# Clustered attention and two mixer layers on one core: AV products spread over three tiles, and the transposes of avT moved ahead of the next scores

**Profiler page.** One profiled execution on the slowest core, in us unless ns is written; L12 is line 12 of the kernel. 1 busy time (PEld: TensorE's weight loads), 2 busy tenths in 40 slices (PEclk: granted clock), 3 DMA queues, 4 the chain that ended last, 5 costly groups with the idle time before them and its releaser, 6 DMA issues.

```text
span 759.9 us, 12519 instructions
## 1 busy us (share of the span) xinstructions
PE 748.9 (99%) x4187; PEld 675.9 (89%) x4187; DVE 553.7 (73%) x865; ACT 387.0 (51%) x708; POOL 267.3 (35%) x280
## 2 busy tenths in 40 slices
PE   7989999999999999999999999999999999999998
PEld 7979999999999889888898889988988989889986
DVE  4788999999999777676677555556955556975554
ACT  4678888888888655343363222344440354423410
POOL 1352332233577523312565212235461244423000
PEclk9999999999999999999999999999999999999999
DMA  9824553444534013422111122111211111341002
GB/s 300 196 68 129 154 125 99 119 114 105 128 92 120 1 57 116 138 91 71 56 56 56 24 75 69 56 56 56 83 29 56 55 57 56 102 148 56 28 29 83
DMA packets 64043, 66.65 MB, mean 88 GB/s; under 512 B 6400, under 2 KB 53824, under 8 KB 64000
## 3 DMA queue, kind: packets, MB, share of 16 engines
q1 hardware_dynamic: 63856, 66.05, 30.5%
q10 hardware_dynamic: 144, 0.03, 0.0%
HBM read 42.27 MB, written 4.72 MB: 62 GB/s over the span
## 4 chain that ended last, share of the span: by engine, by line
PE 94%; DVE 3%; ACT 1%; POOL 1%; issue 1%; DMA 0%; DVEq 0%; ACTq 0%
PE bank L1271 30%; PE bank L1249 25%; PE back L799 8%; PE back L813 4%; PE front L717 4%; PE back L815 4%; PE front L720 4%; PE bank L1175 2%; PE bank L1190 2%; PE bank L1221 2%; PE front L741 2%; PE back L824 1%; PE bank L1201 1%; PE back L777 1%; PE bank L1144 1%
## 5 line engine op out<-in xcount | busy, mean ns | idle before, releaser
L1411 ACT ACTIVATE qT_hi<-h 128x768 fp32r<-128x768 f32 x52 | 44.0, 846 | 221.8 <-DVE h L1608 168.6
L1271 PE MATMUL bank<-w_hi,kT_hi 128*128 128x512 f32 x336 | 133.2, 396 | 0.0
L1271 PE MATMUL bank<-w_lo,qT_hi 128*128 128x512 f32 x336 | 132.6, 395 | 0.0
L1271 PE MATMUL bank<-w_hi,qT_hi 128*128 128x512 f32 x336 | 131.5, 391 | 0.2 <-DVE w_lo L1591 0.2
L1249 PE MATMUL bank<-bc_lo,a_hi 128*128 128x384 f32 x364 | 122.5, 337 | 0.0
L1249 PE MATMUL bank<-bc_hi,a_hi 128*128 128x384 f32 x364 | 122.4, 336 | 0.0
L1249 PE MATMUL bank<-bc_hi,a_lo 128*128 128x384 f32 x364 | 121.8, 335 | 0.0
L1608 DVE TENSOR_TENSOR h<-bank,h 128x384 f32<-128x384 f32 x130 | 69.5, 551 | 53.5 <-PE bank L1249 53.4
L1083 POOL TENSOR_TENSOR a_raw<-a_raw 128x256 f32<-128x256 f32 x26 | 23.6, 908 | 235.0 <-DMA a_raw<-in_moe_w_ch_dram 235.0
L1596 DVE SCALAR_TENSOR_TENSOR kT_hi<-h,qT_hi 128x768 fp32r<-128x768 f32 x52 | 63.9, 1229 | 54.7 <-ACT qT_hi L1411 54.5
L655 DVE TENSOR_TENSOR pT_lo<-back,pT_hi 128x384 fp32r<-128x384 f32 x192 | 97.9, 551 | 5.4 <-ACT pT_hi L552 2.7
(11 more groups left out here) (172 smaller groups left out, 1404.3 us busy)
## 6 DMA issues: line engine op xcount, KB each, us to landing
a_raw<-in_moe_w_ch_dram SPq DMA_DIRECT2D x56, 256.0 KB, 3.2
w_raw<-in_moe_w_ch_dram SPq DMA_DIRECT2D x56, 256.0 KB, 2.7
Q<-qT_hi SPq DMA_DIRECT2D x64, 96.0 KB, 2.2
K<-kT_hi SPq DMA_DIRECT2D x64, 96.0 KB, 2.2
q_raw<-in_q_dram SPq DMA_DIRECT2D x8, 384.0 KB, 6.5
k_raw<-in_k_dram SPq DMA_DIRECT2D x8, 384.0 KB, 7.7
Q<-qT_lo SPq DMA_DIRECT2D x32, 96.0 KB, 2.1
K<-kT_lo SPq DMA_DIRECT2D x32, 96.0 KB, 2.1
```

Of the source, the lines that this page charges most:

```text
L1271: last = nc.tensor.matmul(acc[k][:, :], y[hs_at(n)][:, e, k * P:(k + 1) * P], w[n % 2][:, e, :], start=(start and i == 0), stop=(stop and ...
L1411: nc.scalar.activation(hs_hi[0][:, e, :], h[:, e, :], ACT.Relu).then_inc(hs_hi_made, 1)
```

**Starting point.**

- time, median of 3: 763.26 us
- the profiled execution: 762.05 us, its span 759.9 us
- PE busy: 748.9 us (99%)
- DVE busy: 553.7 us (73%)
- ACT busy: 387.0 us (51%)
- POOL busy: 267.3 us (35%)
- in 100 to 150 us: PE, DVE, ACT busy: 50.00, 47.39, 42.35 us
- granted TensorE clock: 1.00 in every stretch

**Task.**

```python
# q, k, v: (2, 8, 768, 64) f32; centroids: (8, 16, 64)
q_assign = argmax(einsum('bhsd,hcd->bhsc', q_n, c_n), -1)      # likewise k_assign
mask     = q_assign[:, :, :, None] == k_assign[:, :, None, :]
scores   = where(mask, q @ k.T / sqrt(D), -1e9)
attn     = exp(scores - max(scores, -1))
attn     = attn / (sum(attn, -1) + 1e-9)
x        = attn @ v                                            # (2, 768, 512)
u        = x + (x.T @ U @ V).T
x        = u + relu(u @ w_ch1) @ w_ch2                         # first mixer, width 2048
u        = x + (relu(x.T @ w_tok1) @ w_tok2).T
out      = u + relu(u @ v_ch1) @ v_ch2                         # second mixer, width 1536
```

**Patch.**

`AV` part 0 now runs in the group's first tile behind `T`, part 1 in the second tile and part 2 in the third, each of these ahead of `T`. `F` of the group before runs at the end of the third tile, behind its `T` and so ahead of the next tile's `S`; it ran behind that `S`. On ScalarE `fin` stands ahead of `exp(t + 1)` instead of behind it. In the last pair the `F` of the last group but one moves into the loop in the same manner.

```diff
@@ pair_steps
         G, part = t // GT, t % GT
         if t + 2 < TPP or not last:
             steps.append(("S", t + 2, 0))
-        if part == 0 and not (first and G < 2):
-            steps.append(("F", G - 2, 0))
-
-        before, after = {0: ([], []), 1: ([0], [1]), 2: ([2], [])}[part]
-        if first and G == 0:
-            before, after = [], []
-        elif first and t == GT + 1:
-            before, after = [], [0, 1]
-        steps += [("AV", G - 1, p) for p in before] + [("T", t, 0)] + [("AV", G - 1, p) for p in after]
+        running = not (first and G == 0)
+        if running and part > 0:
+            steps.append(("AV", G - 1, part))
+        steps.append(("T", t, 0))
+        if running and part == 0:
+            steps.append(("AV", G - 1, part))
+        if running and part == GT - 1:
+            steps.append(("F", G - 1, 0))
         if last and t == TPP - 2:
             steps.append(("MIX", 0, 0))
     if last:
-        steps += [("F", GPP - 2, 0), ("MIX", 1, 0)] + [("AV", GPP - 1, part) for part in range(AV_PARTS)]
+        steps += [("MIX", 1, 0)] + [("AV", GPP - 1, part) for part in range(AV_PARTS)]
         steps += [("MIX", 2, 0), ("F", GPP - 1, 0)]
     return steps
@@ scalar, body
                 for t in range(TPP):
+                    if t % GT == 0 and not (first_pair and t // GT < 2):
+                        fin(t // GT - 2)
                     if t + 1 < TPP or not last_pair:
                         exp(g, t + 1)
...
-                    if t % GT == 0 and not (first_pair and t // GT < 2):
-                        fin(t // GT - 2)
                     high(t, 0)
                     high(t, 1)
```

**Predicted.** The prediction took a once-per-group loop through VectorE's copy, F and TensorE's list to bound: about 7.4 us against 6.65, so 0.75 to 0.9 us more over about 31 groups, 23 to 28 us. It forecast 788 us, range 778 to 796.

**Outcome.** The kernel now needs 3.2% more time.

The kernel takes 787.16 us after the change (median of four runs, 787.0 to 787.29) against 763.28 us before it. The ratio is 1.0325, with a 95% interval from 1.0313 to 1.0337, so the change made it 3.2% slower.

What follows compares the result with a forecast made beforehand.

Steps and rivals of the forecast that it cites:

- The loop as the cause: Attention: F waits for VectorE's copy and the next S stands behind F, closing a loop once per group, about 7.4 us.
- The sum: Attention, one group: start-to-start distances from copy through F, S, T, AV, low parts and maximum to copy, about 7.4 us.
- Copy to F: From VectorE's copy to TensorE's F: about 0.78 us, being 0.55 and about 0.2 for the signal and the weights.
- The scores behind F: TensorE's S that now follows F in its order: 0.70 us to the next operation.
- the AV part behind T: TensorE's AV part that follows the first T after F: 0.70 us to the next operation.
- 0.75 to 0.9 us more a group: Attention: a group grows by 0.75 us, perhaps 0.9; over about 31 groups 23 to 28 us.
- The loop of before, 6.0 us, did not bind: Kernel before, attention: the same loop without the first S and one AV part, about 6.0 us, so not binding.
- VectorE and TensorE are both nearly full: Attention before the change: both engines nearly full in a group of three tiles that takes 6.65 us.
- The 0.2 us that the row maximum waited once a group: Attention before: row maximum waits for scores behind lumped AV products, 4.5 us in 150 us; the change's aim.
- the strongest case on the other side: VectorE copies early enough that TensorE hardly waits; only the 0.2 us wait goes, 31 times: about 757 us; faster 0.06.
- fin lies beside the loop and has slack: ScalarE: fin, placed ahead of the exponential, lies beside the loop and has slack; no size given.

**Why the prediction was right.**

The forecast was 788 us with a range of 778 to 796, and 787.16 us was measured. The main cause of the slowdown is a loop of dependencies through three engines, a chain of waits that leads back to its own start one group later. It takes 7.39 us per group of three tiles, where TensorE's own work had set 6.65 us. The change put F (the transposes of the copied AV bank) ahead of the next scores and a second AV part ahead of the second tile's T. F waits for VectorE's copy; that copy stands behind a row maximum, the maximum behind the low part of the second tile's T, and this T now stands behind F, two sets of scores, a T and two AV parts.

**The loop as the cause: right, and shown by its dose.** One AV part taken out of the loop (part 1 put behind the second tile's T) gave 776.3 us. One more put in (part 2 ahead of that T) gave 808.0 us, with 8.10 us from copy to copy. With the row maximum taken out, by copying first, the kernel took 770.8 us. With AV part 2 also ahead of the third tile's scores it took 762.5 us, level with the kernel before, although F and fin stayed where the change had put them and the products stayed spread over the three tiles. So each of these places can be had without loss; what costs is what the order around it puts into the loop.

**The sum: right, in part by luck.** The loop was put at about 7.4 us and measured 7.39, but two errors offset each other. Copy to F was taken as 0.78, with an estimated 0.2 us for the signal and the weights; it is 0.61, so F starts 0.06 us behind the copy's end. The scores behind F were taken as 0.70 and are 0.80, and the AV part behind T was taken as 0.70 and is 0.79. The forecast of 0.75 to 0.9 us more a group met 0.78 us (7.47 less 6.69, over 31 distances), which is 24.3 us and the whole difference. Inside a pair the growth is 0.77 us; the turns between pairs grow by about 1.0 us, and one group by 1.8 us, which no term of the sum stands for.

**"The loop of before, 6.0 us, did not bind": right, but not the only one.** The prediction wrote down a single loop. With F moved alone that loop is short, and yet the kernel took 777.3 us. A second loop binds there, from the third tile's scores over their maximum, the copy and F through TensorE's list, 6.98 us. With the products spread alone it took 776.8 us, and with the spread and the early fin, but F behind the scores, 777.6 us. There a third loop binds, near 7.05 us: the copy, F and then ScalarE's fin, which has to read the bank before the early AV part 0 may write it. The profile puts this wait down mostly to the low part, but AV part 0 starts 0.12 to 0.23 us behind fin's end in 24 of 31 groups of either run, and the low part is done earlier. In the changed kernel the named loop is the longest of the three; fin ends 0.6 us before AV part 0 there (156.11 and 156.71).

**"VectorE and TensorE are both nearly full": half right.** In the kernel before every piece of the chain over one group was TensorE's. VectorE, busy for 47.39 of 50 us, was no second bound. The 0.2 us that the row maximum waited once a group lay outside that chain. So the strongest case on the other side, 757 us by winning back this wait, had little to win: in the version without any loss from the copy the row maximum no longer waits for scores, and a group inside a pair took 6.54 us instead of 6.61, but the kernel ended at 762.5 us.

**"fin lies beside the loop and has slack": right in the changed kernel** (with fin alone put back it took 786.9 us), and wrong for fin by itself. With fin alone moved in the kernel before it took 794.6 us, because fin then waits for the late F and the exponential waits for fin, and the second tile's scores wait 0.81 us for that exponential. The three parts of the change cost 15, 15 and 32 us alone and 24 us together, so they can't be priced one by one and added.

The Trainium skill, page "Trainium Architecture — The Big Picture", section "Inside one NeuronCore", says that each engine has its own instruction stream and that the engines synchronize only through semaphores. The traces agree as far as the order goes: in the run with fin alone moved, ScalarE stood idle for 0.49 us until TensorE's F released fin, and made the exponential, which stands behind fin in its list, only after fin (152.31 against 151.93).

**What to carry to other kernels.**

When engines are coupled in both directions, write down the loops that go once around a period and add start-to-start distances along each; the period is the longest of them or the fullest engine's own work, whichever is more. An instruction that waits for another engine should stand in its list where the waited-for result is already there, and what makes that result should stand as early as its own inputs allow. Moving the waiter earlier without moving the producer only pulls all that follows the waiter into the loop. Even loads per tile and small waits on an engine that is not in the chain are no reason to reorder: look at the chain before and count every loop that the new order closes, not only the first one found. Where an instruction waits for several others, the profile's name for the releaser is an inference: compare the end of each with the start that follows, over many groups.

**What the runs showed of the hardware.**

Where the loop over head pairs turns, the first scores of a pair come 0.25 us later in the kernel after, with the release put down to "issue", 5 times and 1.3 us in 150 us. The waits of the kernel before show no such line over the same stretch. The line goes with the place of F. It stands five times over the whole attention in each of the seven traces in which F ends a pair's list, and at most once in each of the six others. A cause would be that TensorE, held by its wait for the copy, reaches the turn late and has nothing ready behind it; this was not tested apart.

A start-to-start distance on TensorE depends on what stands ahead. Scores that follow transposes take 0.80 us to the next operation (155.34 to 156.14), scores that follow AV products 0.71 us (157.50 to 158.21). What follows them makes no difference: in the kernel before, scores behind transposes and ahead of AV products took 0.80 us as well (153.07 to 153.87). The extra 0.09 us lies at the first matmuls. The AV products show it too: the first to the second takes 0.26 us behind transposes (156.71 to 156.97) and 0.17 us behind scores (158.21 to 158.38).

One small VectorE instruction, on 128x3 elements just ahead of the copy, takes 0.16 us in nearly all groups. In the group that takes 8.79 us after the change it took 1.29 us, and in the same group of the version that ended at 762.5 us it took 2.20 us; the longest before the change was 0.72 us. The copy and F wait behind it, which is most of what makes that group longer than the others. No run tells what holds it up.
